# 47-point transforms in quarters of the array, with a new slot layout and stores by pairs of tiles

## The chip, the core and the metric

The kernel runs on one core of one Trainium2 chip. The metric is the device time of one execution in microseconds. All arithmetic is float32; large products are split into high and low parts (type fp32r) and three products each.

## The reference, cut to what matters

```python
X = np.fft.rfft(x, axis=1)                 # x: (2, 3008, 256)
Yr = Xr @ w_r - Xi @ w_i + b_r
Yi = Xr @ w_i + Xi @ w_r + b_i             # then soft threshold 0.01
y = np.fft.irfft(Y, n=3008, axis=1)
h = y @ moe_w_in;  g = max(h, 0) + alpha * min(h, 0);  z = g @ moe_w_out
...                                        # a second layer with another activation
```

3008 = 47 x 64. The transform of the sequence is taken as 47-point transforms (stage A), then 64-point ones with twiddle factors (the forward matrices of the spectral steps), mixing, and the way back.

## The kernel before

**Stage A.** There are 16 tiles (TILES), 8 per batch. Tile t holds 94 rows (47 points x 2 halves, `HALVES`) of 1024 columns, JT = 4 positions x 256 features. It lies in one of 8 slots of `x_sb`, on 96 of 128 partitions: all even ones and every odd one with p mod 4 = 1 (`PARTS`), so three of every four. Tile 0 comes as two transfers of 128 partitions, half the columns each, with the 47-point matrix `fwd_sb` between them; every other tile comes as a part of 64 rows (256 KB, SP's queue) and one of 32 rows (128 KB, ScalarE's or SP's queue, `SCALAR_LOADS`). A tile can be loaded when the products of the tile 8 before it are done.

`real47` (L1112 to L1121) makes two products per tile, one for each half of the columns, `fwd_sb` [128, 96] against 512 columns, into two of four banks. The 96 x 96 matrix is block-shaped: the two halves of the points don't mix. ScalarE copies the left bank to `a_sb` (L589), VectorE the right one (L855). ScalarE then issues the store of the tile to the scratch in HBM, `slots_scratch` (L599), for batch 0; tile 7's store is issued in two halves, by ScalarE (L595) and SP (L377). Batch 1's stores are issued later, in the spectral loop (`LATE_STORES`), one every second step.

**Order.** TensorE's program is: one idle product on zeros (L1105), `real47` for tiles 0 to 14 (`FIRST_TILES`), then 48 spectral steps. In step s it issues forward(s) (two products with the group matrix `gc`, L1131), in step 1 also `real47` of tile 15 (`LATE_TILES`), then mix(s-1) (12 products, L1146) and inverse(s-2) (L1156). From step 36 on, token products and then the two expert layers follow. SP's program is: the x loads, group matrix 0, the right half of tile 7's store, the last x load, a wait for all stores of batch 0 (`a_stored[0]`), then `zt` for pair 0 (L348), the bias, and for each later pair of steps the values `zt`, the matrices `gc`, the store of the inverse pair (L352, waiting for `v_ready`) and every so often the raw weights of the layers. `zt` has 3 slots; the load of pair p waits until forward has passed step 2p - 5.

ScalarE takes all its copies in order of tiles, then splits the mixing weights (`wm_hi`, L618), then the forward results of each step (`xt_hi`, L626 and L627). VectorE: its copies, `wm_lo` (L862, which needs `wm_hi`), then `xt_lo` (L869, L871), then the threshold. mix(0) waits for `wm_lo` and for `xt_lo` of step 0. Between the two transforms the values go through HBM, because a pair of steps needs values of two slots from all 8 tiles of a batch.

## Time and profile before

| | us |
|---|---|
| median of 3 runs | 1176.24 (1176.23 to 1177.63) |
| the profiled execution | 1175.93 |
| its span, first to last instruction | 1173.8 |

| engine | busy us | share |
|---|---|---|
| TensorE (PE) | 1167.1 | 99% |
| its weight loads (PEld) | 1138.4 | 97% |
| VectorE (DVE) | 887.2 | 76% |
| ScalarE (ACT) | 852.6 | 73% |
| GpSimd (POOL) | 687.0 | 59% |

DMA moved 77.61 MB, 66 GB/s on average, most of it early. Engines are named as in the profile; SPq and ACTq are the queues that issue transfers. L1120 is line 1120 of the kernel. A row's last bracket says how long the engine was idle before the instruction and who ended that. Ends of matmul records are modelled, so the distance between starts, best seen on the weight loads, tells what a product takes. A float32 product leaves two records, each with a weight load.

### The profile page before, as it was taken

How to read it: one execution, taken by the hardware profiler on the slowest of the kernel's cores; microseconds unless marked ns; L12 is line 12 of the kernel's file. 1: busy time of each engine (PE TensorE's matmuls, PEld its weight loads, DVE VectorE, ACT ScalarE, POOL GpSimd, SP SyncE). 2: the span in 40 equal slices, each digit the busy share in tenths (PEclk: the TensorE clock that was granted, in tenths of full speed). 3: DMA queues.
4: the chain of work that ended last, by engine and by line, in shares of the span. 5: the costliest groups of instructions: out<-in, count | busy, mean ns of one | idle time of the engine just before them, and what ended most of it. 6: DMA issues, size and time to landing. Idle time of an engine off the chain costs nothing.

```text
span 1173.8 us, 20998 instructions
## 1 busy us (share of the span) xinstructions
PE 1167.1 (99%) x6946; PEld 1138.4 (97%) x6946; DVE 887.2 (76%) x1678; ACT 852.6 (73%) x1880; POOL 687.0 (59%) x718
## 2 busy tenths in 40 slices
PE   9999999999999999999999999999999999999998
PEld 3899999999999999999999999999999999999998
DVE  4787777777777777777777787778778787878776
ACT  3445567777676777777677688888888787878776
POOL 1017647577565767666556566665757575756554
PEclk9999999999999999999999999999999999999999
DMA  9788411111121201202005500000000000000000
GB/s 354 228 258 267 153 55 44 52 42 54 54 70 40 68 28 41 95 27 68 19 5 177 197 19 2 27 1 28 1 28 1 27 1 27 1 27 1 14 15 27
DMA packets 41644, 77.61 MB, mean 66 GB/s; under 512 B 4672, under 2 KB 21184, under 8 KB 41536
## 3 DMA queue, kind: packets, MB, share of 16 engines
q1 hardware_dynamic: 38784, 67.82, 17.5%
q10 hardware_dynamic: 2752, 8.45, 2.0%
q8 instruction: 56, 0.92, 0.3%
q14 instruction: 52, 0.43, 0.1%
HBM read 45.97 MB, written 30.28 MB: 65 GB/s over the span
## 4 chain that ended last, share of the span: by engine, by line
PE 99%; DVE 0%; DMA 0%; issue 0%; SPq 0%; ACT 0%
PE bank L1272 45%; PE bank L1180 39%; PE bank L1146 6%; PE bank L1165 2%; PE bank L1120 2%; PE bank L1156 2%; PE bank L1131 2%; DMA x_sb<-x 0%; DVE g_sb L985 0%; DVE y_sum L881 0%; DVE bank L970 0%; DVE y_tile L1007 0%; ACT xc_hi L653 0%; DVE r L905 0%; DVE bank L975 0%
## 5 line engine op out<-in xcount | busy, mean ns | idle before, releaser
L519 POOL TENSOR_TENSOR g_lo<-g_sb,g_hi 128x376 fp32r<-128x376 f32 x510 | 505.4, 1002 | 362.5 <-ACT g_hi L784 361.6
L1272 PE MATMUL bank<-g_hi,w_out_hi 128*128 128x376 f32 x1024 | 342.8, 335 | 0.0
L1272 PE MATMUL bank<-g_hi,w_out_lo 128*128 128x376 f32 x1024 | 341.5, 333 | 0.0
L1180 PE MATMUL bank<-xc_hi,w_in_hi 128*128 128x376 f32 x896 | 302.5, 338 | 0.1
L1180 PE MATMUL bank<-xc_hi,w_in_lo 128*128 128x376 f32 x896 | 299.6, 334 | 0.0
L1180 PE MATMUL bank<-xc_lo,w_in_hi 128*128 128x376 f32 x896 | 299.0, 334 | 0.0
L784 ACT ACTIVATE g_hi<-g_sb 128x376 fp32r<-128x376 f32 x512 | 261.1, 510 | 45.6 <-DVE g_sb L985 28.7
L1272 PE MATMUL bank<-g_lo,w_out_hi 128*128 128x376 f32 x1024 | 259.6, 334 | 0.0
L1272 PEld LDWEIGHTS bank<-g_hi,w_out_hi 128*128 128x128 f32 x1024 | 192.2, 188 | 0.5
L1272 PEld LDWEIGHTS bank<-g_hi,w_out_lo 128*128 128x128 f32 x1024 | 192.7, 188 | 0.0
L1272 PEld LDWEIGHTS bank<-g_lo,w_out_hi 128*128 128x128 f32 x1024 | 184.2, 188 | 0.0
L1180 PEld LDWEIGHTS bank<-xc_hi,w_in_hi 128*128 128x128 f32 x896 | 168.3, 188 | 0.8 <-DVE g_sb L985 0.4
L1180 PEld LDWEIGHTS bank<-xc_hi,w_in_lo 128*128 128x128 f32 x896 | 168.5, 188 | 0.0
L1180 PEld LDWEIGHTS bank<-xc_lo,w_in_hi 128*128 128x128 f32 x896 | 168.4, 188 | 0.0
L773 ACT ACTIVATE act_a<-bank,half 128x376 f32<-128x376 f32 x192 | 109.1, 568 | 44.1 <-PE bank L1180 43.3
L775 ACT ACTIVATE act_a<-act_a 128x376 f32<-128x376 f32 x256 | 132.9, 519 | 8.1
L985 DVE SCALAR_TENSOR_TENSOR g_sb<-bank,neg_alpha,g_sb 128x376 f32<-128x376 f32 x192 | 115.5, 602 | 3.1 <-ACT bank L769 2.8
L768 ACT ACTIVATE g_sb<-bank 128x376 f32<-128x376 f32 x192 | 91.8, 478 | 34.4 <-PE bank L1180 33.2
L958 DVE TENSOR_TENSOR partial<-u,bank 128x376 f32<-128x376 f32 x128 | 69.4, 542 | 60.1 <-PE bank L1180 59.1
L989 DVE SCALAR_TENSOR_TENSOR g_sb<-bank,act_a 128x376 f32<-128x376 f32 x192 | 104.4, 544 | 4.8 <-ACT act_a L775 1.2
L965 DVE TENSOR_TENSOR h<-partial,bank 128x376 f32<-128x376 f32 x128 | 69.6, 544 | 41.6 <-PE bank L1180 41.4
L769 ACT ACTIVATE bank<-bank 128x376 f32<-128x376 f32 x192 | 92.2, 480 | 0.0
(84 smaller groups left out, 1528.8 us busy)
## 6 DMA issues: line engine op xcount, KB each, us to landing
gc<-group_consts SPq DMA_DIRECT2D x24, 256.0 KB, 4.5
zt<-slots_scratch SPq DMA_DIRECT2D x24, 256.0 KB, 4.0
inverse_scratch<-v_sb SPq DMA_DIRECT2D x24, 256.0 KB, 3.3
ut<-inverse_scratch SPq DMA_DIRECT2D x16, 384.0 KB, 5.1
slots_scratch<-a_sb ACTq DMA_DIRECT2D x15, 384.0 KB, 5.6
out<-y_tile SPq DMA_DIRECT2D x30, 188.0 KB, 1.9
x_sb<-x SPq DMA_DIRECT2D x17, 256.0 KB, 6.8
prep_raw<-wpack SPq DMA_DIRECT2D x16, 256.0 KB, 2.9
```

Of the source, the lines that this page charges most:

```text
L519: pool.tensor_tensor(g_lo[kind][:, :], g_sb[n % 3][:, :], g_hi[kind][:, :].bitcast(f32), ALU.subtract)\
L768: act.activation(gg, h, ACT.Relu)
L769: act.activation(h, h, ACT.Relu, scale=-1.0).then_inc(act_done, 1)
L773: act.activation(a, h, ACT.Relu, bias=half[:, 0:1], scale=0.5).then_inc(root_ready, 1)
L775: act.activation(a, a, ACT.Square).then_inc(act_done, 1)
L784: act.activation(g_hi[kind][:, :], g_sb[n % 3][:, :], ACT.Copy).then_inc(hi_ready, 1)
L965: dve.tensor_tensor(h22[:, :], partial[:, :], c12_bank[:, 0:N], ALU.add).then_inc(h_ready[C22], 1)
L985: dve.scalar_tensor_tensor(out=gg, in0=h_of(kind), scalar=neg_alpha[:, f:f + 1], in1=gg, op0=ALU.mult, op1=ALU.add).then_inc(g_ready, 1)
L989: dve.scalar_tensor_tensor(out=gg, in0=h_of(kind), scalar=1.0, in1=a, op0=ALU.max, op1=ALU.min).then_inc(g_ready, 1)
L1146: last = pe.matmul(y_bank[:, 0:D], xs[s % SLOTS][:, c, at:at + P], ws[:, (part * DC + c) * D:(part * DC + c + 1) * D], start=n == 0, stop= ...
L1180: done = pe.matmul(bank_of[:, 0:N], w_part[:, fp, w * P:(w + 1) * P], x_part[q % 2][:, xs, :], start=first and n == 0, stop=last_one and n ...
L1272: last = pe.matmul(acc_bank[k][c][:, 0:N], w[:, fp, upper * D + c * P:upper * D + (c + 1) * P], g_part[kind][:, :], start=first and n == 0 ...
```

## The change

- The 47-point matrix is now [128, 64]: the same 47 x 47 matrix twice, once per half of the partitions. Half 0 of the points lies on partitions 0 to 63, half 1 on 64 to 127, in 48 places each (`PLACES`: the even ones and every fourth), so again on three of every four partitions.
- `real47` makes four products per tile, for each half h of the rows and each half c of the columns. Each takes 64 partitions of x and 64 columns of the matrix and writes 64 partitions of a bank: (h, c) is the quarter of the array. The banks of a tile are now one per h, with both halves of the columns on the two halves of the partitions; the copies take 128 partitions. Only the second product of each h counts up `a_done`.
- The slots in `a_sb` lie on three of every four partitions too. Stores take two tiles at once, in a part of 64 partitions and one of 32, each to its own scratch tensor; a row of the store is 8 KB. For batch 0 ScalarE issues both after each odd tile, for batch 1 one every second step.
- `zt` is loaded with two transfers of 64 partitions (128 KB each), one for each c. The rows of the forward matrices are permuted to match, on the host.
- Tile 0 comes as one transfer, ahead of `fwd_sb`. All 16 tiles are done before the first spectral step; `LATE_TILES` and the split store of tile 7 are gone.

```diff
--- before.py
+++ after.py
...
-FIRST_TILES = TILES - 1
-LATE_TILES = {1: FIRST_TILES}
-LATE_STORES = {2 * n + 2: TILES_PER_BATCH + n for n in range(TILES_PER_BATCH)}
+QUARTER = P // 2
+SLOTS_47 = N1 + 1
+PLACES = tuple(range(0, QUARTER, 2)) + tuple(range(1, QUARTER, 4))
+LATE_STORES = {2 * n + 2: (TILES_PER_BATCH + n // 2 * 2, n % 2) for n in range(TILES_PER_BATCH)}
...
+SLOTS_OF_PART = (QUARTER // 2, QUARTER // 4)
...
-    fwd = np.zeros((ROWS_PAD, ROWS_PAD))
+    fwd = np.zeros((P, QUARTER))
+    places = np.array(PLACES)
...
-            fwd[half:ROWS:2, 2 * slot + half] = f
+            fwd[QUARTER * half + places[0:N1], PLACES[slot]] = f
...
+    order = np.arange(2 * N2).reshape(2, HALVES, TILES_PER_BATCH, 2, 2).transpose(3, 0, 2, 1, 4).reshape(P)
+    fwd_g = fwd_g[:, order]
...
-    az = nc.dram_tensor("slots_scratch", [BATCH, SCRATCH_ROWS, D], f32, kind="Internal").ap()
+    az = [nc.dram_tensor(f"slots_scratch{part}", [BATCH, 2 * count * J, D], f32, kind="Internal").ap()
+          for part, count in enumerate(SLOTS_OF_PART)]
...
-    az_rows = az.rearrange("b (p j) d -> b p (j d)", j=J)
+    az_rows = [part.rearrange("b (p j) d -> b p (j d)", j=J) for part in az]
+    az_pairs = [part.rearrange("b (c h t p) d -> b c h p t d", c=2, t=2, p=QUARTER) for part in az]
...
-    az_pairs = az.rearrange("b (h t p) d -> (b h) p t d", t=2, p=P)
...
-        a_sb = sb("a_sb", [ROWS_PAD, TILES, TILE_COLS], scope=step_a)
+        a_sb = sb("a_sb", [P, TILES, TILE_COLS], scope=step_a)
...
-        fwd_sb = sb("fwd_sb", [P, ROWS_PAD], scope=fft)
+        fwd_sb = sb("fwd_sb", [P, QUARTER], scope=fft)
...
-        x_half_in = sem("x_half_in")
...
+        def store_a(eng, t, part):
+            b, q = divmod(t, TILES_PER_BATCH)
+            eng.wait_ge(a_left, t + 2)
+            eng.wait_ge(a_right, t + 2)
+            partitions = PARTS[part][2]
+            eng.dma_start(az_rows[part][b, :, q * HALF_COLS * 2:(q + 2) * HALF_COLS * 2], a_sb[partitions, t:t + 2, :])\
+               .then_inc(a_stored[b], 16)
...
-                sp.dma_start(zt[p % SLOTS][:, :, :], az_pairs[p, :, :, :]).then_inc(zt_in[p % SLOTS], 16)
+                b, h = divmod(p, PAIRS // 2)
+                part = int(h >= SLOTS_OF_PART[0] // 4)
+                for c in range(2):
+                    sp.dma_start(zt[p % SLOTS][c * QUARTER:(c + 1) * QUARTER, :, :],
+                                 az_pairs[part][b, c, h - part * SLOTS_OF_PART[0] // 4, :, :, :])\
+                      .then_inc(zt_in[p % SLOTS], 16)
...
-            sp.dma_start(x_tile(0)[:, 0:HALF_COLS], x[0:P, 0:HALF_COLS]).then_inc(x_half_in, 16)
+            sp.dma_start(x_tile(0), x[0:P, :]).then_inc(x_in[0], 16)
...
-            sp.dma_start(x_tile(0)[:, HALF_COLS:], x[0:P, HALF_COLS:]).then_inc(x_in[0], 16)
-            for t in range(FULL_TILES, TILES - 2):
+            for t in range(FULL_TILES, TILES):
...
-            load_x(TILES - 2)
-            t = TILES_PER_BATCH - 1
-            sp.wait_ge(a_right, t + 1)
-            sp.dma_start(az_rows[0, 0:ROWS_PAD, t * TILE_COLS + HALF_COLS:(t + 1) * TILE_COLS],
-                         a_tile(t)[:, HALF_COLS:]).then_inc(a_stored[0], 16)
-            load_x(TILES - 1)
-            sp.wait_ge(a_stored[0], 16 * (TILES_PER_BATCH + 1))
+            sp.wait_ge(a_stored[0], 16 * TILES_PER_BATCH)
...
-                act.activation(a_tile(t)[:, 0:HALF_COLS], bank_a[0:ROWS_PAD, :], ACT.Copy).then_inc(a_left, 1)
-            def store_a(t):
-                b, q = t // TILES_PER_BATCH, t % TILES_PER_BATCH
-                act.wait_ge(a_left, t + 1)
-                if t == TILES_PER_BATCH - 1:
-                    act.dma_start(az_rows[b, 0:ROWS_PAD, q * TILE_COLS:q * TILE_COLS + HALF_COLS],
-                                  a_tile(t)[:, 0:HALF_COLS]).then_inc(a_stored[b], 16)
-                    return
-                act.wait_ge(a_right, t + 1)
-                act.dma_start(az_rows[b, 0:ROWS_PAD, q * TILE_COLS:(q + 1) * TILE_COLS],
-                              a_tile(t)).then_inc(a_stored[b], 16)
+                act.activation(a_tile(t)[:, 0:HALF_COLS], bank_a[:, :], ACT.Copy).then_inc(a_left, 1)
...
-            for t in range(FIRST_TILES):
+            for t in range(TILES):
...
-                if t < TILES_PER_BATCH:
-                    store_a(t)
+                if t % 2 and t < TILES_PER_BATCH:
+                    store_a(act, t - 1, 0)
+                    store_a(act, t - 1, 1)
...
-                if s in LATE_TILES:
-                    copy_a(LATE_TILES[s], a_bank[0])
...
-                    store_a(LATE_STORES[s])
+                    store_a(act, *LATE_STORES[s])
...
-                dve.tensor_copy(a_tile(t)[:, HALF_COLS:], bank_a[0:ROWS_PAD, :]).then_inc(a_right, 1)
-            for t in range(FIRST_TILES):
+                dve.tensor_copy(a_tile(t)[:, HALF_COLS:], bank_a[:, :]).then_inc(a_right, 1)
+            for t in range(TILES):
...
-                if s in LATE_TILES:
-                    copy_a(LATE_TILES[s], a_bank[1])
...
-                    pe.matmul(xt_bank[0][0:ROWS_PAD, :], zeros[:, 0:ROWS_PAD], zeros[:, 0:HALF_COLS],
+                    pe.matmul(xt_bank[0][:, :], zeros[:, 0:P], zeros[:, 0:HALF_COLS],
...
-            def real47(t, banks):
-                for part, copied in enumerate((a_left, a_right)):
-                    if t == 0 and part == 0:
-                        pe.wait_ge(x_half_in, 16)
-                    else:
-                        pe.wait_ge(x_in[t], 16 if t < FULL_TILES else 32)
+            def real47(t):
+                pe.wait_ge(x_in[t], 16 if t < FULL_TILES else 32)
+                for h, copied in enumerate((a_left, a_right)):
...
-                        pe.wait_ge(copied, t - 1 if t < FIRST_TILES else t)
-                    pe.matmul(banks[part][0:ROWS_PAD, :], fwd_sb[:, :], x_tile(t)[:, part * HALF_COLS:(part + 1) * HALF_COLS],
-                              start=True, stop=True).then_inc(a_done, 1)
+                        pe.wait_ge(copied, t - 1)
+                    rows = slice(QUARTER * h, QUARTER * (h + 1))
+                    for c in range(2):
+                        last = pe.matmul(a_bank[(2 * t + h) % 4][QUARTER * c:QUARTER * (c + 1), :], fwd_sb[rows, :],
+                                         x_tile(t)[rows, c * HALF_COLS:(c + 1) * HALF_COLS], start=True, stop=True)
+                    last.then_inc(a_done, 1)
...
-                    pe.wait_ge(zt_in[slot], 16 * uses + 16)
+                    pe.wait_ge(zt_in[slot], 32 * uses + 32)
...
-            for t in range(FIRST_TILES):
-                real47(t, [a_bank[(2 * t + part) % 4] for part in range(2)])
+            for t in range(TILES):
+                real47(t)
...
-                if s in LATE_TILES:
-                    real47(LATE_TILES[s], a_bank[0:2])
...
-    order = list(range(0, P, 2)) + list(range(1, P, 4))
-    used = sorted(order)
+    order = [p for _, _, partitions in PARTS for p in range(P)[partitions]]
+    points = [QUARTER * h + p for h in range(HALVES) for p in PLACES[0:N1]]
...
-    tiles[:, used[:ROWS]] = x.reshape(BATCH, ROWS, TILES_PER_BATCH, TILE_COLS).transpose(0, 2, 1, 3)\
-                             .reshape(TILES, ROWS, TILE_COLS)
+    tiles[:, points] = x.reshape(BATCH, N1, HALVES, TILES_PER_BATCH, TILE_COLS).transpose(0, 3, 2, 1, 4)\
+                        .reshape(TILES, ROWS, TILE_COLS)
...
-    fwd = np.zeros((P, ROWS_PAD), fwd47.dtype)
-    fwd[used] = fwd47
...
-        "fwd47": fwd,
+        "fwd47": fwd47,
```

## Rows read from the trace of the kernel before

**Rows 1.** Page: busy time by engine; shares of the chain that ended last

```profile
PE 1167.1 (99%) x6946; PEld 1138.4 (97%) x6946; DVE 887.2 (76%) x1678; ACT 852.6 (73%) x1880; POOL 687.0 (59%) x718
...
PE bank L1272 45%; PE bank L1180 39%; PE bank L1146 6%; PE bank L1165 2%; PE bank L1120 2%; PE bank L1156 2%; PE bank L1131 2%; DMA x_sb<-x 0%; DVE g_sb L985 0%; DVE y_sum L881 0%; DVE bank L970 0%; DVE y_tile L1007 0%; ACT xc_hi L653 0%; DVE r L905 0%; DVE bank L975 0%
```

**Rows 2.** Chain in order of time, 6 to 36 us: start, us, what

```profile
6.00 25.77 PE bank L1120 x58
31.77 0.89 PE bank L1131 x8
32.66 1.72 PE bank L1120 x4
34.38 1.67 PE bank L1146 x12
```

**Rows 3.** Stages: length, busy of PE, PEld, DVE, ACT, POOL; clock, DMA share, GB/s

```profile
0.00:8.00 8.00, 6.04 (x7) 1.55 (x8) 3.45 (x6) 2.08 (x3) 3.82 (x8) 1.00 0.72 214
8.00:28.00 20.00, 20.00 (x48) 7.51 (x47) 8.02 (x12) 7.00 (x12) 0.00 (x0) 1.00 1.03 407
14.00:18.00 4.00, 4.00 (x11) 1.59 (x10) 1.37 (x2) 1.69 (x3) 0.00 (x0) 1.00 1.04 422
34.00:70.00 36.00, 35.84 (x278) 34.56 (x278) 29.33 (x80) 13.80 (x45) 0.00 (x0) 1.00 0.74 229
70.00:80.00 10.00, 10.00 (x80) 9.75 (x79) 8.13 (x23) 3.74 (x12) 1.75 (x4) 1.00 0.99 317
```

**Rows 4.** Timeline at the start (start, us); then all of L1120: min/median/max ns

```profile
3.66 2.02 PE L1120 MATMUL bank<-x_sb,fwd_sb 128*96 128x512 f32 x2 [0.19 <-DMA fwd_sb<-fwd]
...
7.21 0.20 PEld L1120 LDWEIGHTS bank<-x_sb,fwd_sb 128*96 128x96 f32 x1 [0.82 <-DMA x_sb<-x]
7.58 0.16 PEld L1120 LDWEIGHTS bank<-x_sb,fwd_sb 128*96 128x96 f32 x1 [0.17 <-issue]
8.01 0.16 PEld L1120 LDWEIGHTS bank<-x_sb,fwd_sb 128*96 128x96 f32 x1 [0.27 <-issue]
...
L1120 PE MATMUL bank<-x_sb,fwd_sb x64: 592/592/1168, 3.7 to 33.8; 128*96 128x512 f32 x64
```

**Rows 5.** DMA issues up to 36 us: count, KB each, median us to landing

```profile
x_sb<-x SPq DMA_DIRECT2D x17, 256.0 KB, 6.8
slots_scratch<-a_sb ACTq DMA_DIRECT2D x7, 384.0 KB, 6.8
...
wm_raw<-wmix ACTq DMA_DIRECT2D x1, 512.0 KB, 8.0
```

**Rows 6.** Timeline before the first mixing product, ACT, DVE and weight loads

```profile
30.95 0.59 ACT L589 ACTIVATE a_sb<-bank 96x512 f32<-96x512 f32 x1 [1.12 <-PE bank L1120]
...
31.44 1.14 ACT L618 ACTIVATE wm_hi<-wm_raw 128x512 fp32r<-128x512 f32 x2
...
31.81 0.69 DVE L855 COPY a_sb<-bank 96x512 f32<-96x512 f32 x1 [1.03 <-PE bank L1120]
...
32.42 1.28 DVE L862 TENSOR_TENSOR wm_lo<-wm_raw,wm_hi 128x512 fp32r<-128x512 f32 x2
...
34.35 0.19 PEld L1146 LDWEIGHTS bank<-wm_hi,xt_hi 128*128 128x128 f32 x1 [0.82 <-DVE wm_lo L862]
```

**Rows 7.** SP: a wait (us in total, times, longest) and the load behind it

```profile
SPq L348 <- DMA slots_scratch<-a_sb: 6.6, 1, 6.6
...
28.03 0.39 SPq L348 DMA_DIRECT2D zt<-slots_scratch  x1
```

**Rows 8.** SP after 34 us: wait for v; loads of zt (ns), their landing

```profile
SPq L352 <- ACT v_sb L635: 62.3, 22, 7.9
...
L348 SPq DMA_DIRECT2D zt<-slots_scratch x24: 377/448/624, 28.0 to 134.4; - x24
...
DMA to landing us min/median/max: 2.9/4.0/7.0
```

## The prediction

> **What bounds the kernel now.** I read the page first: TensorE is busy for 1167.1 us of the span of 1173.8, and the chain of work that ended last is 99% TensorE, of which the line of the 47-point transforms (L1120) has 2% [rows 1]. The change can only act in the first 34.4 us, up to the first mixing product, and on what it leaves behind for the spectral steps. The chain in order of time shows those 34.4 us: 58 records of L1120 without a break from 6.00 us, 8 of the forward transform, then the last 4 of L1120, and mixing begins at 34.38 [rows 2]. So TensorE is the bound there by its own account. The table by stages shows what stands right behind it: from 8 to 28 us the DMA engines are 1.03 busy and move 407 GB/s [rows 3]. Two resources are full at once; relief for one meets the other. After 34 us TensorE is busy nearly all the time and never waits long for a transfer.
>
> **Part 1, the products.** One old product of 512 columns leaves two records, each behind its own weight load, and the loads follow each other every 0.43 us (7.58, 8.01) [rows 4]. So a tile (two products, four records) takes 4 x 0.43 = 1.72 us. The new tile has four products of 512 columns, eight records, each in a 64x64 quarter. No row of before shows two products running in different parts of the array, so I bound it from both sides. If all four quarters stream together, a tile takes two records' time, 0.86 us. If none do, it takes 8 x 0.43 = 3.44 us. 64 columns don't shorten a record: its time is that of the 512 columns streamed. The nearest row is the old product itself, and it fits both ends. Between them lies a case which that row suggests: the two records of one product need the same quarter, one after the other, so if starts keep program order, product two can start only beside the second record of product one. Then two records overlap at any time, a tile takes 8/2 x 0.43 = 1.72 us, and nothing is won.
>
> What the products must reach is less than it looks. DMA sets a floor. A 96-row tile is 384 KB or 0.393 MB, its 64-row part 256 KB, the mixing weights 512 KB [rows 5]. Up to the last x tile it must move: x 0.52 + 15 x 0.393 = 6.42 MB, the matrix 0.03, the stores of batch 0 8 x 0.393 = 3.15, the mixing weights 0.52, the first group matrix (256 KB) 0.26, together 10.38 MB. Before, 214 GB/s x 8 us + 407 x 20 = 9.85 MB were through at 28 us [rows 3]; the rest at 407 needs 1.3 us more. The last x part stands behind the mixing weights in ScalarE's queue, so the last tile is complete at about 29.3 us. With tile 0 there at about 5.9, the tiles then come every (29.3 - 5.9) / 15 = 1.56 us, and any product time below that is hidden by the loads. A tenth off 1.72 would do. I take full or near-full overlap, 0.86 to 1.3 us per tile, as likeliest, as the four address separate rows, columns and banks, and put the last product's end at 29.3 + 1.1 = 30.4 us.
>
> The Trainium skill, page "TensorE: Matmul & The Clock Gate", Part 3, says products in different parts run together, and that a run of four row parts gained 3.07 times; it also says matmuls start and end strictly in program order, which is the rule that speaks against this change. No run here shows either yet. By the first a tile would take about 4 x 0.86 / 3.07 = 1.12 us (an estimate), by the second 1.72 us.
>
> **Part 2, the late tile and the tail.** The last tile leaves the spectral loop and goes ahead of forward(0): its 1.72 us between 32.66 and 34.38 [rows 2] go, but all of stage A now ends before forward(0). What follows the last product is a chain on ScalarE and VectorE. Before, VectorE took its last copy at 31.81, then the low weights (32.42, 1.28 us), then the low parts of step 0, and mixing began at 34.38, its first weight load having waited 0.82 us [rows 6]: 2.57 us from copy to mixing. Now the two halves of a tile finish together where the left one had been 0.86 us ahead, so ScalarE's copy (0.59) and half of its high weights (1.14/2) are late by some 0.6 us: VectorE's low weights start 1.2 us after the last product in place of 0.61. Chain: 3.1 us. forward(0) and forward(1), 0.89 us, fit beside it. Mixing begins at 30.4 + 3.1 = 33.5 us in place of 34.38: **-0.9 us**.
>
> **Part 3, the beginning.** x tile 0 comes as one transfer; the product at 3.66 us on its half [rows 4] is gone and TensorE waits until about 5.9 us. The first two records of before took 1.06 us and more, against 0.59 later [rows 4], so a slow beginning is there anyway. Where DMA sets the pace this costs nothing: tile 1 was not there before 7.21 us [rows 4]. Where TensorE sets it, it costs 0.86 us. The matrix is 32 KB in place of 48 and now stands behind 512 KB; the first product needs that x anyway.
>
> **Part 4, copies and stores.** Copies are 128 partitions instead of 96 at the same 512 columns; I take 0.59 and 0.69 us unchanged [rows 6], under the 1.56 us between tiles. The stores move the same bytes in 8 KB rows from partitions spread over the whole array: 8 issues per batch on ScalarE's queue in place of 7 plus 2 halves, and a pair must be whole first, which delays half of each by one tile. What waits for them is SP, for a_stored[0]. Before, it waited 6.6 us and got zt's load out at 28.03 [rows 7]. Now tile 7 need not wait for products: before, those of tile 7 ended at 6.0 + 0.7 + 30 x 0.43 = 19.6; now its x, 3.27 MB with what precedes and the first stores beside it, is in after some 14 us by the rates above. The two queues then share 407 GB/s, ScalarE's has some 3.3 MB left up to its last store at 10 us, so the stores are through by about 26, and zt(0) lands behind the x loads by 29.5, before forward(0). On SP the store and its wait between the last two x loads go. Whether 8 KB rows from spread partitions go faster than 407 GB/s no row shows; at 422, the best pace for the 8.67 MB after 8 us, the end comes 0.8 us sooner, at 390 0.9 us later. I take 407 and keep both.
>
> **Part 5, the spectral steps.** zt comes as two loads of 64 partitions. SP issues 24 more at 0.45 us, where its waits for v alone come to 62 us [rows 8]. Queued behind them are gc, the inverse stores and the raw weights. DMA share there is 0.74, and 0.99 in the most crowded stretch, at 229 and 317 GB/s [rows 3]. A step has 18 TensorE records, 278 in 36 us, so it takes 2.3 us [rows 3]. If a 64-partition load went at half speed, 262 KB would take 1.3 instead of 0.65 us per pair of steps, 4.6 us: share +0.14. Loads are asked for five steps (11.5 us) ahead and land after 4.0, at most 7.0 us [rows 8]; I take zero, and 0 to 3 us as its bounds.
>
> The Trainium skill, page "SBUF — State Buffer", section "Door 1", says that 64 adjacent partitions reach only half of the DMA ports and bring half the bandwidth: by it the share rises as just worked out, over 1 in one stretch only. No row of before shows such a load.
>
> **Sum.** 1175.93 (the profiled execution: span 1173.8 and 2.1 around it) - 0.9 = 1175.0. The median of the runs is 0.3 higher, 1176.24, so I forecast 1175.3. All later work is TensorE's chain and moves with the first mixing product one for one.
>
> **Rivals.**
> A. Half overlap by program order, 1.72 us a tile. For it: two records per product on one quarter. The stage is then 5.9 + 64 x 0.43 = 33.4, and 0.7 for the slow start (58 records took 25.6 us in place of 24.9 [rows 2]), up to 1.5 as the product at 3.66 no longer precedes; 34.1 to 34.9. The left half again ends early, chain 2.57: mixing at 36.7 to 37.5, +2.3 to +3.1. Time 1178.5 to 1179.3, middle **1178.9, slower**. It decides from 1.56 us per tile upward.
> B. The quarters don't overlap: 5.9 + 128 x 0.43 + 0.7 + 2.6 = 64.2, +29.8: **1206**. The change would not do what it says.
> C. The clock falls. TensorE idles about half of every 1.56 us, then 2 us in the tail. All granted clocks of before read 1.00 while its first records took 1.17 us [rows 4]; at that pace, half, a tile of 0.86 takes 1.7 us, the last product ends 0.8 later, and mixing(0), 1.67 us [rows 2], costs up to 1.6 more: +2.4, **1177.7**.
> D. DMA takes the new rows and the whole first tile better: 422 GB/s from 8 us on (0.8 us) and 2.1 in place of 1.71 MB before that (1.0 us): 1.8 us more, **1173.5**.
> E. The 64-partition loads come late in the crowded stretch around 70 to 80 us: 2 to 3 us of stalls, **1177.5**.
>
> **Chances.** Forecast 0.41, A 0.28, B 0.07, C 0.12, D 0.09, E 0.03. 0.2% is 2.35 us, about what a measurement of this kernel can tell from no change: below 1173.9 is faster, above 1178.6 slower. Faster: most of D and a little of the forecast, 0.12. Slower: B and two thirds of A, with a tenth of C and E, 0.27. Same 0.61. Left out of the range are B and a tenth at the edges: 1173.3 to 1179.8. Cases of one sign don't hold most of the chance; the forecast's own range is 1174.0 to 1176.3.
>
> **What would show it.** In the profile of after: the spacing of L1120's weight loads (0.21 us or less for the forecast, 0.43 for B, four products in 1.72 us for A); TensorE idle before L1120 for x_sb throughout (forecast) or never (A); the DMA rate from 8 to 28 us (407, or more for D); the last x tile's landing near 29.3; the start of the first mixing record, 33.5 forecast, 37 A; durations of L1146's first records for C; waits of L1131 for zt after 34 us for E. The prediction is wrong if the DMA floor is lower than 29.3 us, or if products of different quarters wait for each other.

## The result: 3.9 us slower

After the change the kernel takes 1180.12 us (median of 13 runs, 1178.33 to 1183.23); before takes 1176.27 (13 runs beside them). The ratio is 1.0033, with a 95% interval of 1.0024 to 1.0041: a third of a percent slower, above the 1178.6 us from which the forecast called it slower, and outside the forecast's range. The profiled execution took 1180.48 us with a span of 1178.3, 4.5 us above before's 1173.8 [rows 1]. So the forecast of 1175.0 for a profiled execution missed by 5.5 us.

The page of after: busy time by engine, and the chain's shares by line (L1122 is the 47-point transform, L1134 forward, L1149 mixing, L1159 inverse, L370 zt's load, L361 gc's, L348 the stores of stage A, L340 the parts of x).

```profile
PE 1159.2 (98%) x7010; PEld 1134.1 (96%) x7010; DVE 887.8 (75%) x1678; ACT 852.6 (72%) x1880; POOL 686.8 (58%) x718
...
PE bank L1275 45%; PE bank L1183 39%; PE bank L1149 6%; PE bank L1168 2%; PE bank L1134 2%; PE bank L1159 2%; DMA x_sb<-x 1%; PE bank L1122 1%; DMA fwd_sb<-fwd 0%; ACT a_sb L606 0%; ACTq L348 0%; DVE wm_lo L867 0%; DVE g_sb L988 0%; DVE a_sb L860 0%; ACTq L340 0%
```

TensorE is busy 8 us less than in [rows 1] and yet ends later. The first reading is whether the quarters overlap. Weight loads of after in stage A (start, us, number joined at the end), and all products of L1122 with what they waited for:

```profile
11.65 0.18 PEld L1122 LDWEIGHTS bank<-x_sb,fwd_sb 64*64 64x64 f32 x4 [0.25 <-issue]
12.08 0.18 PEld L1122 LDWEIGHTS bank<-x_sb,fwd_sb 64*64 64x64 f32 x4 [0.25 <-issue]
```

```profile
L1122 PE MATMUL bank<-x_sb,fwd_sb x128: 588/639/1113, 4.6 to 32.1; 64*64 64x512 f32 x128
...
  DMA x_sb<-x: 23.2, 15
```

Four loads go in every 0.43 us, where one went before [rows 4]. All four quarters stream together, and TensorE waits for x 15 times, 23.2 us in all. Up to the last tile the kernel is bound by its transfers. The chain in order of time, as in [rows 2]:

```profile
19.57 12.01 DMA x_sb<-x
...
31.63 1.10 PE bank L1122 x8
...
32.75 0.60 ACT a_sb L606
33.34 0.53 ACT wm_hi L625
...
33.89 1.29 DVE wm_lo L867 x2
...
35.87 2.49 PE bank L1149 x12
38.36 0.85 PE bank L1134 x4
39.21 1.78 PE bank L1149 x12
```

The last x part takes 12.01 us to land, and mixing starts at 35.87 us, 1.49 later than before. Then mix(0) takes 2.49 us in place of 1.67 and forward(2) 0.85 in place of the 0.44 or so of later ones. Stages as in [rows 3] (length, busy of PE, PEld, DVE, ACT, POOL; granted clock, DMA share, GB/s):

```profile
0.00:8.00 8.00, 5.48 (x18) 1.48 (x22) 3.92 (x6) 2.08 (x3) 3.82 (x8) 1.00 0.74 241
8.00:28.00 20.00, 13.28 (x92) 3.08 (x84) 8.30 (x12) 6.95 (x12) 0.00 (x0) 0.91 1.01 403
28.00:29.00 1.00, 0.92 (x9) 0.37 (x13) 0.00 (x0) 0.00 (x0) 0.00 (x0) 1.00 0.98 385
29.00:31.00 2.00, 1.03 (x12) 0.15 (x4) 1.38 (x2) 1.19 (x2) 0.00 (x0) 1.00 0.84 225
34.00:37.00 3.00, 1.13 (x7) 1.16 (x8) 2.25 (x6) 1.26 (x5) 0.00 (x0) 0.89 0.71 196
37.00:70.00 33.00, 33.00 (x251) 32.27 (x250) 25.94 (x69) 12.40 (x40) 0.00 (x0) 0.96 0.66 213
```

The granted clock, 1.00 in every stage of [rows 3], is 0.91 here in the stage in which TensorE waits for x, and 0.89 and 0.96 in the two behind the tail's wait; in such a mean some of the time is at 1.2 GHz and the rest at 2.4. And from 29 us the transfers move 225 GB/s, not 403.

The third loss is far later. SyncE's issues ahead of it:

```profile
107.70 1.24 SPq L370 DMA_DIRECT2D zt<-slots_scratch  x2
108.98 0.60 SPq L361 DMA_DIRECT2D gc<-group_consts  x1
...
110.22 0.94 SPq L389 DMA_DIRECT2D ut<-inverse_scratch  x2
111.20 2.32 SPq L370 DMA_DIRECT2D zt<-slots_scratch  x2
113.56 0.59 SPq L361 DMA_DIRECT2D gc<-group_consts  x1
```

Before, SyncE's issue of the matrices gc(18), which forward(36) needs:

```profile
108.92 0.54 SPq L342 DMA_DIRECT2D gc<-group_consts  x1
```

TensorE's forward products of after:

```profile
115.53 0.68 PE L1134 MATMUL bank<-gc,zt 128*128 128x128 f32 x4 [1.33 <-issue]
...
120.70 0.68 PE L1134 MATMUL bank<-gc,zt 128*128 128x128 f32 x4 [0.31 <-issue]
```

"issue" names nothing, but forward(34) needs the zt and gc asked for at 107.70 and 108.98. The halves of zt were there in time: they landed within 3.0 us, by 111.3. The matrices gc(17) took 6.5 us and landed at 115.4, and forward(34) starts 0.1 us behind that, at 115.53. Before, they were asked for at 105.49, took 4.4 us and landed at 109.9, 1.5 us ahead of forward(34) at 111.36. So what waits is not zt, but the matrices asked for behind its two halves. The same holds for forward(36): gc(18), asked for at 113.56, landed 7.0 us later, at 120.6, and the product starts at 120.70. Before had nothing to spare there: gc(18) landed at 116.1 and forward(36) started at 116.22, some 0.2 us late.

To see where the loss falls I take the start of each forward product minus that of the same product before. This offset is 2.67 us at forward(3), stays there up to forward(33), and is 4.48 from forward(36) to the last. So of the 4.5 us, 1.49 are the late start, 1.18 the slow products behind it, and 1.8 were added from forward(34) to forward(36). The same reading of each kernel's profiled execution (us), with the medians of all runs:

| kernel | mixing starts | offset at f(3) | at f(19) | at f(20) | at f(33) | at the end | median | ratio, 95% interval |
|---|---|---|---|---|---|---|---|---|
| before | 34.38 | 0 | 0 | 0 | 0 | 0 | | |
| after | 35.87 | 2.67 | 2.67 | 2.67 | 2.68 | 4.48 | 1180.12 | 1.0033, 1.0024-1.0041 |
| b_split_zt | 34.50 | 0.13 | 0.13 | 0.13 | 0.16 | 0.59 | 1176.79 | 1.0007, 0.9997-1.0016 |
| b_all_first | 36.98 | 2.61 | 2.61 | 2.60 | 2.63 | 2.65 | 1177.78 | 1.0014, 1.0005-1.0023 |
| a_late_tile | 37.45 | 3.88 | 3.88 | 3.88 | 4.67 | 6.10 | 1178.82 | 1.0018, 1.0008-1.0028 |
| a_sp_x | 34.07 | -0.31 | -0.31 | -0.31 | -0.28 | 0.69 | 1178.46 | 1.0014, 1.0003-1.0026 |
| a_act_zt | 34.63 | 0.26 | 0.26 | 0.25 | 0.66 | 4.08 | 1179.60 | 1.0023, 1.0014-1.0031 |
| a_busy | 38.17 | 3.79 | 3.79 | 3.94 | 4.42 | 5.02 | 1179.98 | 1.0034, 1.0020-1.0048 |
| a_fill | 37.72 | 3.67 | 3.67 | 4.00 | 4.15 | 4.68 | 1179.82 | 1.0023, 1.0014-1.0032 |
| a_best | 35.69 | 1.63 | 1.63 | 1.63 | 1.66 | 2.30 | 1178.46 | 1.0016, 1.0006-1.0026 |
| a_sp_fq | 35.88 | 1.50 | 1.50 | 2.77 | 2.92 | 3.06 | 1179.90 | 1.0021, 1.0012-1.0030 |
| a_sp_fq_u18 | 35.40 | 1.02 | 1.02 | 2.66 | 2.77 | 2.93 | 1178.72 | 1.0011, 1.0002-1.0019 |
| a_whole_zt | 37.25 | 2.88 | 6.84 | 6.84 | 6.84 | 6.99 | 1183.87 | 1.0059, 1.0045-1.0074 |
| a_whole_sp | 36.78 | 2.40 | 6.51 | 6.50 | 6.51 | 6.51 | 1181.66 | 1.0052, 1.0036-1.0068 |

A profiled execution is one draw: a_late_tile's was a late one of its runs (1182.08), a_sp_x's an early one (1176.69). Mechanisms are read from the profiles, sizes from the medians. The kernels ran in several batches, and before's median beside them was anywhere from 1176.14 to 1177.01, so sizes are compared by the ratios; a_busy has 8 executions, a_whole_zt and a_whole_sp have 5 each, the others 11 to 13. One execution of a_fill, 1618.78 us at a granted clock of 0.656, is left out as slow.

### The profile page after: what moved, and what is told of

It is laid out like the page before. It is cut to its first block, busy times and chain, and to the rows that moved or that the text cites. A ratio compares the mean times of both kernels' runs of the same rounds, so it can differ in the third digit from the quotient of the medians.

```text
span 1178.3 us, 21135 instructions
## 1 busy us (share of the span) xinstructions
PE 1159.2 (98%) x7010; PEld 1134.1 (96%) x7010; DVE 887.8 (75%) x1678; ACT 852.6 (72%) x1880; POOL 686.8 (58%) x718
## 4 chain that ended last, share of the span: by engine, by line
PE 97%; DMA 1%; DVE 1%; issue 0%; ACT 0%; ACTq 0%; SPq 0%
PE bank L1275 45%; PE bank L1183 39%; PE bank L1149 6%; PE bank L1168 2%; PE bank L1134 2%; PE bank L1159 2%; DMA x_sb<-x 1%; PE bank L1122 1%; DMA fwd_sb<-fwd 0%; ACT a_sb L606 0%; ACTq L348 0%; DVE wm_lo L867 0%; DVE g_sb L988 0%; DVE a_sb L860 0%; ACTq L340 0%
```

## Experiments

**1. Do the quarters overlap by themselves?** a_serial makes TensorE wait for each quarter product.

```diff
+                        last.then_inc(a_part, 1)
+                        pe.wait_ge(a_part, 4 * t + 2 * h + c + 1)
```

> The changed kernel with a wait after each of the four products of a tile, so that no two quarters work at once. If the quarters really run side by side in the changed kernel, a tile now takes four times 0.86 us and more, 16 tiles some 60 us, and mixing begins near 68 us: 1210 to 1216. If they were not overlapped in the first place (the rows of the changed kernel would then mislead), mixing begins before 40 us.

Measured 1286.82 us, far more than either number. All products of L1123, the line of the quarter products there, and two in their place:

```profile
L1123 PE MATMUL bank<-x_sb,fwd_sb 64*64 64x512 f32 x128 | 124.8, 1077 | 10.0 <-PE bank L1123 5.5 <-DMA fwd_sb<-fwd 1.0
```

```profile
18.89 1.97 PE L1123 MATMUL bank<-x_sb,fwd_sb 64*64 64x512 f32 x2
```

One product takes its two records one after the other, 1.97 us, at a pace of 1077 ns each where before's took 592 [rows 4]; the granted clock of the whole execution reads 1.00 all the same. A tile is 8.2 us in place of 1.1. So the overlap in after is real: it goes when each quarter product must wait for the one before. The size was missed because the products ran at half pace, which the expectation did not have in it; why they did at a granted 1.00 stays open.

**2. The late tile alone.** b_all_first takes before, and moves only its tile 15 ahead of forward(0).

```diff
-FIRST_TILES = TILES - 1
-LATE_TILES = {1: FIRST_TILES}
+FIRST_TILES = TILES
+LATE_TILES = {}
```

> The kernel before with only tile 15 moved ahead of forward(0), its products as they were. If the tail after the last product (copy, mixing weights, xt) is what the move exposes, as I worked it out, mixing begins 2.2 to 2.8 us later, at 36.6 to 37.2 us, and the total is 1178.5 to 1179.1, with the granted clock at 1.00. If the tail is hidden beside forward(0) and forward(1), it begins within 0.9 us of 34.4 and the total is 1176.3 to 1177.2.

TensorE's timeline of b_all_first, forward(0) and (1), then the first mixing product:

```profile
34.22 1.05 PE L1131 MATMUL bank<-gc,zt 128*128 128x128 f32 x8
36.98 0.36 PE L1146 MATMUL bank<-wm_hi,xt_hi 128*128 128x256 f32 x1 [1.71 <-DVE xt_lo L871]
```

Stage A ends at 34.22, and mixing starts 2.76 us later, TensorE waiting 1.71 of them for VectorE. The profile gives +2.65 at the end, as expected for an exposed tail. The median, 1177.78, lies in neither of the two expected ranges: 1.6 us above before, so the mechanism is shown and its size in most executions is smaller. What was to pay for the move is an earlier end of stage A.

**3. Put the tile back behind forward(1).** a_late_tile does this in the changed kernel, with its copies.

```diff
+                if s in LATE_TILES:
+                    real47(LATE_TILES[s], a_bank[0:2])
```

> The changed kernel with tile 15 put back behind forward(1). If the landing of the last x tile at 31.6 us is what holds back the first mixing product (35.87 us), mixing now begins at 34.2 to 34.8 us and the total is 1178.6 to 1179.2. If the mixing weights, which land at 31.2 us in the same queue, hold it as much, mixing begins no earlier than 35.3 us and the total is 1179.6 to 1180.1.

TensorE in a_late_tile, forward(0) and (1), then the tile:

```profile
33.53 2.08 PE L1140 MATMUL bank<-gc,zt 128*128 128x128 f32 x8 [3.34 <-DMA zt<-slots_scratch]
35.53 1.99 PE L1128 MATMUL bank<-x_sb,fwd_sb 64*64 64x512 f32 x8
```

Here forward(0) waited 3.34 us for zt(0), and with the clock down (0.50 from 34 to 37 us) it took 2.08 us and the tile 1.99. Mixing began at 37.45, in neither expected place. Over the runs the ratio to before is 1.0018, against 1.0033 for after, and the median, 1178.82, is in the range of the first theory; the profiled execution, a late one, can't confirm it. It shows that behind the last x tile there is a second transfer that can hold back mixing, zt(0).

**4. Order of the last x parts.** In a_sp_x SyncE issues the 32-row parts of tiles 12 to 15, which ScalarE issued between its copies and stores.

```diff
-SCALAR_LOADS = tuple(range(FULL_TILES, X_SLOTS)) + tuple(range(TILES_PER_BATCH + 4, TILES))
+SCALAR_LOADS = tuple(range(FULL_TILES, X_SLOTS))
```

> The changed kernel with the 32-row parts of tiles 12 to 15 issued by SP instead of ScalarE. If the last tile is late because its part stands in ScalarE's queue behind the stores and the mixing weights, it now lands at 29 to 30 us, mixing begins at 33.8 to 34.8 us and the total is 1178.3 to 1179.0. If the sum of the bytes sets its landing whatever the queue, it lands at 31 to 31.6 us as now and the total is 1180.1.

TensorE in a_sp_x: the last four tiles, forward(0), mixing, and forward(36):

```profile
25.55 5.39 PE L1122 MATMUL bank<-x_sb,fwd_sb 64*64 64x512 f32 x32 [0.50 <-DMA x_sb<-x]
31.97 1.16 PE L1134 MATMUL bank<-gc,zt 128*128 128x128 f32 x8 [1.03 <-DMA zt<-slots_scratch]
34.07 0.36 PE L1149 MATMUL bank<-wm_hi,xt_hi 128*128 128x256 f32 x1 [0.94 <-DVE xt_lo L876]
...
116.90 0.68 PE L1134 MATMUL bank<-gc,zt 128*128 128x128 f32 x4 [1.03 <-DMA zt<-slots_scratch]
```

Mixing starts at 34.07, and the offset is -0.31: in this execution the change kept a third of the forecast gain. Then forward(36) waits 1.03 us; the row names zt, but the last half had landed at 116.3, and gc(18) landed at 116.8. The last four tiles ran partly at the lower clock (5.39 us, where after has two in 1.95). Mixing starts 3.13 us after the last product ended at 30.94, as in after, and VectorE goes from the low weights to the low parts without a pause: so it is the tail that sets the start here too. The 1.03 us that forward(0) waited for zt(0) lay beside it, and what the slow tiles cost isn't known. The median, 1178.46, and the start of mixing fit the first theory. The ratio to before falls from after's 1.0033 to 1.0014, yet the profile of one run, 0.7 us behind before at the end, is better than the median's 1.7 us.

**5. Halves of zt alone.** b_split_zt is before with zt asked for in two loads of 64 partitions.

```diff
-                sp.dma_start(zt[p % SLOTS][:, :, :], az_pairs[p, :, :, :]).then_inc(zt_in[p % SLOTS], 16)
+                for c in range(2):
+                    sp.dma_start(zt[p % SLOTS][c * 64:(c + 1) * 64, :, :],
+                                 az_pairs[p, c * 64:(c + 1) * 64, :, :]).then_inc(zt_in[p % SLOTS], 16)
```

> The kernel before with one edit: each load of zt is made as two loads of 64 partitions. If the second issue of zt on SP's queue is what makes TensorE wait 1.3 us before forward(36) in the changed kernel, the same wait appears here near 111 us, behind the two ut loads, and the total is 1177.5 to 1178.1. If that wait comes from another part of the change (the later start, the stores in pairs), there is none here and the total stays at 1176.3.

TensorE in b_split_zt, forward(36):

```profile
116.80 0.68 PE L1133 MATMUL bank<-gc,zt 128*128 128x128 f32 x4 [0.50 <-issue]
```

The wait before forward(36) is 0.50 us, where before's start there is 0.2 us late and its profile names no wait. It ends as gc(18) lands, 6.8 us after it was asked for at 109.94. The median is 0.1 us higher, within what can't be told from nothing, so of the first theory the wait is there and the time is not. Halves alone bring the wait, but not its size in after.

**6. Is it SyncE's issuing?** a_act_zt lets ScalarE issue the second half from pair 3 on.

> The changed kernel with the second half of each zt load from pair 3 on issued by ScalarE instead of SP. If the second issue on SP makes gc and zt late near 114 us, the wait of 1.3 us before forward(34) is gone and the total is 1178.3 to 1179.0. If the 64-partition loads themselves are what makes the transfers late, the wait stays and the total is 1180.1.

TensorE in a_act_zt, forward(36) again:

```profile
118.73 0.93 PE L1146 MATMUL bank<-gc,zt 128*128 128x128 f32 x4 [1.93 <-DMA zt<-slots_scratch]
```

The wait ahead of forward(34) went, but it is absent in a_sp_x too, where SyncE issues both halves. The one ahead of forward(36) grew to 1.93 us, and with the products at a lower clock behind it the offset rose by 3.4. The row names zt, but the product starts 0.1 us after gc(18) landed, 8.8 us after it was asked for. So relieving SyncE did not relieve the kernel: the median, 1179.60, lies between the two expected times.

**7. The same loads whole.** a_whole_zt orders the scratch so that zt comes in one load of 128 partitions again; the stores then have to be split by half, four per pair of tiles in place of two. a_whole_sp adds a_sp_x's edit.

```diff
+            for c in range(2):
+                partitions = slice(QUARTER * c + part, QUARTER * (c + 1), (2, 4)[part])
+                eng.dma_start(az_rows[part][b, c, :, q * HALF_COLS * 2:(q + 2) * HALF_COLS * 2],
+                              a_sb[partitions, t:t + 2, :]).then_inc(a_stored[b], 16)
```

> The changed kernel with the scratch laid out so that zt comes in one load of 128 partitions again; the stores are split by column half instead (four per pair of tiles, 8 KB rows). If the zt loads of 64 partitions cause the waits near 114 us and hold back zt(0), there is no wait of TensorE from 40 to 130 us beyond the 0.4 us that the kernel before has, and the total is 1178.0 to 1178.8. If these waits come from the crowd of transfers whatever their shape, they stay and the total is 1179.8 to 1180.6.

> As the run before, and the 32-row x parts of tiles 12 to 15 by SP. If the late last tile (1.7 us) and the zt loads (1.5 us) are separate causes, 1176.4 to 1177.4, what is left over the kernel before being the clock. If it stays at 1178.4 as with the SP edit alone, the zt loads cost nothing of their own.

The two medians, 1183.87 and 1181.66, are the slowest of the study. ScalarE's row of a_whole_zt in the spectral steps shows why:

```profile
46.86 1.13 ACTq L349 DMA_DIRECT2D slots_scratch<-a_sb  x2
48.09 0.38 ACT L632 ACTIVATE xt_hi<-bank 128x256 fp32r<-128x256 f32 x1 [0.91 <-PE bank L1133]
```

Two stores issued in a row hold ScalarE for 1.13 us, ahead of the high part that the next mixing product needs, and the offset grows by 0.5 us every second step from forward(5) to forward(19), 4.0 in all. But with whole loads the offsets hardly grow from forward(33) on: 0.15 us and nothing, against 1.8 in after and 1.0 in a_sp_x.

In all these kernels forward(36) starts 0.1 us after gc(18) has landed; only in a_whole_sp does it not wait for it. So the growth can be added up: how much later than before gc(18) was asked for, beyond the offset at forward(33), plus how much longer it took to land (times in us):

| kernel | gc(18) asked for | late beyond the offset | to landing | growth, forward(33) to (36) |
|---|---|---|---|---|
| before | 108.92 | 0 | 7.2 | 0 |
| after | 113.56 | 1.96 | 7.0 | 1.80 |
| b_split_zt | 109.94 | 0.86 | 6.8 | 0.42 |
| a_sp_x | 109.49 | 0.85 | 7.3 | 0.96 |
| a_act_zt | 109.81 | 0.23 | 8.8 | 1.86 |
| a_whole_zt | 116.51 | 0.75 | 6.6 | 0.15 |
| a_whole_sp | 115.46 | 0.03 | 6.9 | none |

In after, the growth is the late request: SyncE's two issues of zt at 111.20 take 2.32 us, where before's one takes 0.43. By itself it gives the 1.80; 1.49 of them were lost already at forward(34), where gc(17) was asked for 0.8 us late and took 2.1 us longer to land. In a_act_zt, whose request is hardly late, it is the longer landing.

**8. What a half costs by itself.** The probe adds six groups of transfers behind before's last store, each group waited for.

> The kernel before with transfers added behind its last store, in six groups, each waited for: zt pairs in 128 partitions (10 x 256 KB, 1 KB pieces), the same in two loads of 64 partitions, the same in two loads of 128 partitions (128 KB each), 10 matrices of 256 KB in 2 KB pieces, 8 stores of 96 adjacent partitions (384 KB), 4 pairs of stores from three of every four partitions (512 and 256 KB). If 64 adjacent partitions are a slow shape, group two takes up to twice the time of group three (same count, same bytes), some 14 us against 7 to 8; if not, the same. If the spread rows of 8 KB are faster, the last group takes less than the fifth (3.1 MB each, 7.7 us at 407 GB/s).

SyncE's issues of the first two groups, then the full stretch of all six groups (start:end, length, five engines idle, clock, DMA share, GB/s):

```profile
1173.78 5.16 SPq L470 DMA_DIRECT2D x_all<-slots_scratch  x10
...
1184.83 13.00 SPq L474 DMA_DIRECT2D x_all<-slots_scratch  x20
```

```profile
1176.00:1182.00 6.00, 0.00 (x0) 0.00 (x0) 0.00 (x0) 0.00 (x0) 0.00 (x0) 0.50 0.92 296
1187.00:1197.00 10.00, 0.00 (x0) 0.00 (x0) 0.00 (x0) 0.00 (x0) 0.00 (x0) 0.50 0.66 200
1202.00:1210.00 8.00, 0.00 (x0) 0.00 (x0) 0.00 (x0) 0.00 (x0) 0.00 (x0) 0.50 0.86 263
1214.00:1220.00 6.00, 0.00 (x0) 0.00 (x0) 0.00 (x0) 0.00 (x0) 0.00 (x0) 0.50 1.00 343
1224.00:1232.00 8.00, 0.00 (x0) 0.00 (x0) 0.00 (x0) 0.00 (x0) 0.00 (x0) 0.50 0.96 301
1236.00:1242.00 6.00, 0.00 (x0) 0.00 (x0) 0.00 (x0) 0.00 (x0) 0.00 (x0) 0.50 1.01 415
```

Group 1 is zt whole, in 1 KB pieces: 296 GB/s at a DMA share of 0.92. Group 2 is the same bytes in halves of 64 partitions: 200 GB/s at a share of only 0.66. An issue takes 0.61 us (20 in 13.00), so 0.131 MB per 0.65 us is 201 GB/s: the group is paced by its issuing, or by what makes an issue take that long, and not by busy engines. Per busy engine it moves 200/0.66 = 303 GB/s, whole zt 296/0.92 = 322. Half-size loads over all 128 partitions (group 3) issue in 0.43 us. Group 4, 2 KB pieces, moves 343. Stores go the other way: 301 GB/s for before's form, 96 adjacent partitions and 4 KB rows (group 5), and 415 for the changed form (group 6), so the new stores are the better ones.

**9. The clock.** a_busy adds a whole unread product after each of tiles 7 to 14, a_fill four unread quarter products after each of tiles 7 to 11, and both two whole ones behind forward(1).

> The changed kernel with work added: one product of 512 columns on zeros after each of the tiles 7 to 14, and two on x after forward(1), results thrown away. If TensorE's clock falls because it waits, the granted clock is 1.00 in all stretches, the first mixing takes 1.7 us instead of 2.5, and the total is 1178.8 to 1179.2, 1.2 us less. If it falls for another reason (the products in quarters), it falls here too and the total is 1180.1 or, by the added work, up to 1 us more.

> The changed kernel with work added, cheaper than in the run before: after tiles 7 to 11 four more quarter products (0.86 us, results thrown away) and two whole products after forward(1). If waiting is what lowers TensorE's clock, the granted clock stays at 1.00 in nearly all runs, mixing begins as in the changed kernel (35.9 us or less, as the last tiles are not behind added work) and goes at 1.4 to 1.7 us a step: 1178.3 to 1179.2. If the half clock is mostly spent where TensorE waits anyway, the total stays at 1180.1.

a_busy held the clock at 1.00 in all stages, but whole and quarter products don't run beside each other (29.77, 30.79 and 31.85 are the starts of tile, filler and next tile: 2.08 us a pair), so mixing started at 38.17. In a_fill the last x tile kept TensorE waiting 2.6 us, and 34 to 37 us read 0.50 in spite of the filler. Neither separates the clock from the delay it adds. a_best joins a_sp_x, a_fill and a_act_zt.

> The changed kernel with three edits together: x parts of tiles 12 to 15 by SP, added products after tiles 7 to 11 and after forward(1), the second half of zt by ScalarE. If the three causes (late last tile 1.7 us, clock 1.2, SP's queue 1.5) are separate and add up, 1175.6 to 1176.4, at or under the kernel before. If they share one cause, a single edit takes most of it and the total is 1177.5 to 1178.5.

It held the clock (0.998 to 1.000 in all 12 runs), started mixing at 35.69 and has a_sp_x's median, 1178.46, so the causes did not add up. A test with fewer edits is a_sp_fq: a_sp_x with quarter fillers alone.

```diff
             for t in range(TILES):
                 real47(t)
+                if 7 <= t < 12:
+                    fill_quarters(t)
```

> The changed kernel with SyncE issuing the parts of tiles 12 to 15 (as in a_sp_x) and four extra quarter products after each of tiles 7 to 11, whose results nobody reads; no extra work behind forward(1). It asks what the granted clock costs by itself. Theory (the clock is what lies between a_sp_x's fastest runs and its median): the granted clock reads 1.00 in all stages, mixing starts at 34.0 to 34.4 us, a wait of about 1 us stays ahead of forward(36), and the median is 1176.9 to 1177.4, 1.2 us under a_sp_x's 1178.46. Rival (the spread of a_sp_x's runs is that of transfers landing): the clock reads 1.00 and the median stays at 1178.0 to 1178.8.

Stages of a_sp_fq, TensorE's products that had waited, and SyncE's issues of the halves and matrices that forward(20) needs:

```profile
28.00:34.00 6.00, 3.51 (x26) 0.87 (x27) 2.25 (x5) 2.44 (x5) 0.00 (x0) 1.00 1.10 270
34.00:37.00 3.00, 2.04 (x17) 1.88 (x17) 2.26 (x6) 1.39 (x5) 0.00 (x0) 1.00 0.70 168
37.00:70.00 33.00, 32.84 (x257) 31.93 (x256) 26.68 (x72) 12.73 (x41) 0.00 (x0) 1.00 0.68 221
```

```profile
31.64 1.09 PE L1122 MATMUL bank<-x_sb,fwd_sb 64*64 64x512 f32 x8 [0.79 <-DMA x_sb<-x]
33.76 1.16 PE L1141 MATMUL bank<-gc,zt 128*128 128x128 f32 x8 [1.03 <-DMA zt<-slots_scratch]
...
80.58 0.68 PE L1141 MATMUL bank<-gc,zt 128*128 128x128 f32 x4 [1.11 <-DMA zt<-slots_scratch]
```

```profile
72.57 1.49 SPq L370 DMA_DIRECT2D zt<-slots_scratch  x2
74.10 0.62 SPq L361 DMA_DIRECT2D gc<-group_consts  x1
```

The median went neither way: 1179.90, a ratio of 1.0021 where a_sp_x has 1.0014, with intervals that overlap, and not 1.2 us under. The fillers held the clock in the profiled execution, but the 11 executions read 0.996 to 1.000, so the theory was not fully put to the test; still, the execution at 1.000 took 1179.01, above the expected range.

The profile does price the clock in one place. The last x part landed at 31.6 as in after, although SyncE had asked for it by 18.6 us, and mixing starts at 35.88, as in after at 35.87. From there on the two differ by the granted clock (the first mixing takes 1.69 us here and 2.49 in after), and the offset at forward(3) is 1.50 here and 2.67 in after: 1.17 us. What was gained was lost at forward(20), which waited 1.11 us. The row names zt, but the last half landed at 80.0 and the matrices gc(10) at 80.5, and the product starts at 80.58: gc(10) took the same 6.4 us as in before, and was asked for 1.5 us later in the steps, behind slower issues of a raw weight (0.90 us for 0.47) and of zt (1.49 for 0.43).

Between executions low clock and long time go together: a_sp_x's two slowest runs (1183.15, 1181.84) read 0.994, its six of 0.997 and more have a median of 1177.1, and a_sp_fq's five slowest are its five of 0.997 and less. Which of the two drives the other the runs don't separate; a late transfer makes TensorE wait, and waits precede the low clocks in the profiles read here.

**10. The loads of ut.** a_sp_fq_u18 asks for them behind pair 18's loads, in place of ahead of them.

> As a_sp_fq, and SyncE asks for the two 384 KB loads of ut behind the loads of pair 18 in place of ahead of them. Theory (the wait ahead of forward(36) comes from halves of zt that stand behind the two loads of ut): the wait of about 1 us there is gone, the offset to the kernel before stays as it was at forward(3), and the median is 0.8 to 1.2 us under a_sp_fq's, level with the kernel before. Rival (any crowd of transfers in that stretch would do): the wait moves by a step or two and the median is that of a_sp_fq within 0.3 us.

Inconclusive. The median is 1.2 us under a_sp_fq's, but the intervals of the two ratios overlap, and the profiled a_sp_fq happened to have only 0.13 us of wait at forward(36), so there was nothing left for the edit to remove; both have their growth at forward(20), 1.27 and 1.64 us. Level with before it is not: its interval lies above 1.

## Why the prediction was wrong

- **Part 1, right.** Weight loads every 0.11 us on average (four per 0.43) and 1.09 us a tile, in the 0.86 to 1.3 taken. TensorE waits for x throughout. Rivals A and B are out. By the page "TensorE: Matmul & The Clock Gate" of the Trainium skill, Part 3, products in different parts run together; the estimate from it, 1.12 us, agrees with the 1.09. Its rule on program order, read as rival A read it, would have given 1.72 and doesn't hold for these record pairs.
- **The DMA floor, wrong by 2.3 us: the term of the sum that failed first.** Forecast: the last tile complete at 29.3; measured 31.6. The bytes up to 28 us were right (241 x 8 + 403 x 20 = 9.99 MB, where 9.85 were assumed). The 0.4 MB left were to go at 407 GB/s and alone. In fact 0.385 + 2 x 0.225 MB and more went through before the last x part was there, as SyncE had asked for zt(0) at 27.24 and the bias and zt(1) behind it, which the forecast's list of bytes left out. The zt loads go in 1 KB pieces, of which the probe moves only 200 to 296 GB/s. So both the bytes and the rate were wrong; how much each cost isn't shown. Before shows the same drop (291 GB/s from 28 to 32 us), hidden under products: a stage mean of 407 GB/s was carried past the stage's end. ScalarE's queue order, which I suspected, is not it alone: with SyncE issuing, the last product ended 1.8 us sooner in a_sp_x (30.94) and at after's time in a_sp_fq (32.73).
- **Part 2, right.** From the last tile's data to mixing 31.63 to 35.87 = 4.24 us, forecast 1.1 + 3.1 = 4.2; the tail alone in before costs 2.76 [experiment 2]. Missed was that zt(0), said to land by 29.5, came at 32.5, just before forward(0), and 1.0 us behind stage A in a_sp_x and in a_sp_fq. There the wait still lay beside the tail; in a_late_tile it held back mixing.
- **Part 3, right**: 241 GB/s up to 8 us against 214, and with x late afterwards no loss at the beginning shows. **Part 4, nearly**: 403 GB/s against 407, SyncE through its wait at 27.24 against 26. Rival D has no share. That ScalarE's two issues of 0.5 to 0.6 us each delay its copies was not priced; it kept products back three times, 1.6 us in all, ahead of later waits for x.
- **The clock, rival C, was a term of the likeliest case.** Forecast 1.6 us in mixing and 0.8 in stage A, at a chance of 0.12; the profile shows 1.18 in the first steps and none in stage A, where x was late anyway. TensorE's idle half of each tile followed from Part 1 itself, so it should have stood in the sum. That price is borne out by a_sp_fq's profile, with the same start of mixing and 1.17 us less at forward(3). As a cause of the median it isn't shown: a_busy and a_best, with the clock held, were no faster.
- **Part 5, wrong by 1.8 us.** Zero was taken with bounds up to 3, and a stall by the halves was rival E, at 0.03. The stretch named for it, 70 to 80 us, is where a_sp_fq waited; in after it was the stretch of ut's loads, which the forecast hadn't looked at. Two steps failed. The second issue was put at 0.45 us and called harmless because SyncE waits for v anyway; a pair of issues took 1.24 us, and 2.32 beside ut's, for 0.43. And the margin was worked out for zt, from a median landing of 4.0 us against 11.5 us of steps, but the load that came last was gc, asked for behind zt: in before 5.9 us ahead of forward(34), with 1.5 us to spare, and with nothing to spare at forward(36). The late request of gc(18), 1.96 us, suffices for the 1.8 [experiment 7]. The page "SBUF — State Buffer", section "Door 1", of the Trainium skill says that 64 adjacent partitions get half the bandwidth; the probe's 200 against 296 GB/s leans that way, but at a share of 0.66 it is the issue that paces it, and by the engines' busy time the two forms differ by 6%.

With these put right, the sum is 1175.0 + 2.4 (35.87 in place of 33.5) + 1.2 + 1.8 = 1180.4, where 1180.48 was measured. The three sizes are read from the same execution, so this shows only that no other loss is left in it.

What stays open: what makes a transfer's landing vary by 2 us between executions, and so the share of each term in the median. Why gc(17) took 6.5 us to land in after and 4.4 in before, and gc(18) 8.8 in a_act_zt, isn't shown. That SyncE issues a load of 64 partitions more slowly is measured; why is not. And the two kernels with whole loads, which lose least at forward(36), differ in their stores too; even there one request was 0.75 us late. No version here beats before; the best execution of mixing's start, 34.07, leaves 0.3 us to gain.

## What to carry to other kernels

When a change relieves an engine in a stage where the transfers are full too, the gain is the distance to the transfers' end; work that out with the rate of the last transfers and with everything already asked for, not with the stage's mean. Set the time from issue to need of each load against the longest landing in its stretch, not the median, and do it for the load that is asked for last, behind the one that was changed: a load that gets 0.8 us dearer to issue makes the next one late. When a product waits for two loads, look up when each landed; here the profile named zt, or nothing, where it was gc. And an engine made to wait can start the next stage at a lower clock, 1.2 us here, so price that in the forecast, not in a rival.

## What the runs showed of the hardware

- Four fp32 products of 64x64 quarters, 512 columns each, run fully abreast: eight records in 1.09 us in after; in a_serial, each waited for, the same eight take 8.2 us.
- The granted clock can read 1.00 while records take 1.07 us in place of 0.59 (a_serial, all 128 records of stage A).
- A tile of quarter products and a whole product one after the other take 2.08 us in a_busy, about the sum of the two (1.09 and 1.12 us): they don't run beside each other.
- On SyncE a load of 64 partitions takes 0.61 us to issue, one of 128 partitions with the same bytes 0.43, one with twice the bytes 0.47 (probe, medians). Stores of 8 KB rows from spread partitions reach 415 GB/s, of 4 KB rows from adjacent ones 301.
